# Two-tile attention steps with 64x64 matmul tiles and whole-width loads of k and v

### Which function is being tuned?

```python
scores = scale * np.matmul(q_c, k_c.transpose(0, 1, 2, 4, 3))     # 8 x 8 x 9 blocks of 64 x 64
scores = scores - np.max(scores, axis=-1, keepdims=True)
attn = np.exp(scores)
attn = attn / (np.sum(attn, axis=-1, keepdims=True) + 1e-09)
out = np.matmul(attn, v_c)
...
x = out as 4608 tokens x 512
logits = x @ phi                                                  # 32 slots
d = softmax of logits over the tokens;  slot_input = d.T @ x
h = np.maximum(slot_input[e] @ w1[e], 0.0);  slot_out[e] = h @ w2[e]      # 8 experts
x = softmax of logits over the slots @ slot_out
h = np.maximum(np.maximum(x @ w1, x @ w2), x @ w3)
return h @ w_out
```

### What does the change do?

A step now takes two tiles. q, k and v come in one transfer of 128 partitions each; there are no zero halves. Scores and values use 64x64 tiles of the array: 32 matmuls of 64 columns in a step, the two heads of a pair in two row tiles, into two PSUM banks. The other operations of the stage work on 1,024 columns instead of 512. x is normalised by VectorE out of `pair_x`, transposed back into `pair_x`, and copied out by ScalarE. The zeroing by VectorE and GpSimd is gone, the loop over groups is unrolled, the order of operations on every engine is another, and the arena is 9 instead of 10 quanta, of which 6 (three expert units instead of five) can be refilled early.

```diff
-        bank = [ctx.enter_context(nc.psum_tensor(f"bank{i}", [P, 512], F32)) for i in range(8)]
-        arena = sb("arena", [P, 10 * QW])
+        pair_s, pair_t, pair_x = (ctx.enter_context(nc.psum_tensor(f"pair_{n}", [P, 1024], F32)) for n in "stx")
+        bank = [t[:, 512 * i:512 * i + 512] for t in (pair_s, pair_t, pair_x) for i in range(2)]
+        arena = sb("arena", [P, 9 * QW])
-        EARLY = RING + 10 * QW // UNIT
+        EARLY = RING + 6 * QW // UNIT
...
-                for e in range(2):
-                    sp.dma_start(k_bd[u][64 * e:64 * e + 64, e].rearrange("p c g t -> p (c g t)"),
-                                 kT[2 * g + u, 64 * e:64 * e + 64, :]).then_inc(qk_in[u], 16)
+                sp.dma_start(k_sb[u].rearrange("p c g t -> p (c g t)"), kT[2 * g + u]).then_inc(qk_in[u], 16)
...
-            sp.wait_ge(h1_half, 6)
...
+            def scores(i, u, g):
+                pe.wait_ge(qk_in[u], 32 * (g + 1))
+                wait(pe, shifted, i)
+                for c in range(4):
+                    for pair in range(4):
+                        at = 256 * (c // 2) + CHUNK * pair
+                        for e in range(2):
+                            h = 64 * (c % 2)
+                            mm = pe.matmul(bank[e][h:h + 64, at:at + CHUNK],
+                                           q_sb[u][64 * e:64 * e + 64, c, pair, :],
+                                           k_sb[u][64 * e:64 * e + 64, c, pair, :],
+                                           start=True, stop=True, tile_position=(64 * e, h))
                 mm.then_inc(s_done, 1)
...
+            def values(i, u, g):
+                pe.wait_ge(v_in[u], 16 * (g + 1))
+                pe.wait_ge(pT_sb, i + 1)
+                wait(pe, xT_in_sb, i)
...
+                            mm = pe.matmul(bank[4 + e][h:h + 64, at:at + CHUNK],
+                                           probT[64 * e:64 * e + 64, 4 * (c // 2) + pair, h:h + 64],
+                                           v_sb[u][64 * e:64 * e + 64, c, pair, :],
+                                           start=True, stop=True, tile_position=(64 * e, h))
...
+            def part_logits(i):
+                pe.wait_ge(xT_in_sb, i + 1)
+                wait(pe, l_in_sb, i)
                 for b in range(DB):
...
+                    mm = pe.matmul(ps_lT[32 * b:32 * b + 32, :].rearrange("p (t n) -> p t n", t=2), phi_sb[:, b, :],
+                                   xT[:, :, b, :], start=True, stop=True, tile_position=(0, 32 * b))
...
             def body(g, par):
+                for k in range(2):
+                    i = 2 * g + k
...
                     if exists(i - 2):
+                        values(i - 2, k, g - 1)
                     if exists(i):
                         scores(i, k, g)
+                    if exists(i - 1):
+                        turn_probs(i - 1, (k - 1) % 2)
                     if exists(i - 3):
+                        sum_logits(i - 3)
+                    if exists(i - 2):
+                        turn_x(i - 2, (2 * par + k - 2) % 4)
+                    if k == 1 and has_group(g - 2) and not (isinstance(g, int) and g - 2 == GROUPS - 1):
                         dispatch(g - 2, par)
+                    if exists(i - 2):
+                        part_logits(i - 2)
...
+                dve.tensor_tensor(x_sb[slot].rearrange("p (n e d) -> p e n d", n=8, e=2),
+                                  pair_x[:, :].rearrange("p (e n d) -> p e n d", e=2, n=8),
+                                  rowinv[k][:, :].rearrange("p (n e) -> p e n", e=2).unsqueeze(3)
+                                  .to_broadcast([P, 2, 8, DH]),
                                   ALU.mult).then_inc(x_in_sb, 1)
```

More of the change, by code:

```diff
@@ L85, in soft_moe_kernel @@
         y_sb = [ring_part(512) for _ in range(4)]
+        g_raw = ring_part(FB * 384).rearrange("p (f n) -> p f n", f=FB)
+        g_part = [ring_part(384) for _ in range(2)]
+        m1, m2, h32 = ([ring_part(512) for _ in range(2)] for _ in range(3))
+        assert later[0] <= (4 * EXPERTS - EARLY) * UNIT
         later[0] = (4 * EXPERTS - EARLY) * UNIT
@@ L90, in soft_moe_kernel @@
                             for _ in range(2))
[L91 to L96, removed]
+        assert later[0] <= RING * UNIT
+        work = sb("work", [P, 6032])
         place = [0]
@@ L101, in here, with x_tile @@
             return work[:, place[0] - words:place[0]]
[L104 to L108, removed]
+        xT = here(2 * D).rearrange("p (t b n) -> p t b n", t=2, b=DB)
+        logitT = here(2 * P)
+        place[0] = work.shape[1] - 4 * 2 * D
+        x_sb = [here(2 * D) for _ in range(4)]
+        def x_tile(n):
+            return x_sb[n // 2][:, n % 2 * D:n % 2 * D + D]
         place[0] = 0
@@ L127, in soft_moe_kernel @@
         sel = sb("sel", [P, 4, SLOTS])
[L128 to L131, removed]
+        rowmax = [sb(f"rowmax{i}", [P, 16]) for i in range(2)]
+        rowsum = sb("rowsum", [P, 16])
+        rowsume = sb("rowsume", [P, 16])
+        rowinv = [sb(f"rowinv{i}", [P, 16]) for i in range(2)]
         logits_all = sb("logits", [P, TILES * SLOTS])
@@ L172, in soft_moe_kernel @@
         unscale = sb("unscale", [P, 1])
[L175 to L183, removed]
+        ps_lT = bank[6][:, 0:2 * P]
+        ps_l = bank[6][:, 2 * P:2 * P + 2 * SLOTS].rearrange("p (t s) -> p t s", t=2)
+        ps_acc = bank[7]
+        ps_acc_half = [bank[7], bank[3]]
+        ps_si = bank[6][:, 0:DB * SLOTS].rearrange("p (b s) -> p b s", b=DB)
         ps_h1 = [bank[0], bank[4]]
@@ L282, in soft_moe_kernel, with exists @@
         block = ctx.enter_context(nc.Block())
-        def exists(t):
-            return not isinstance(t, int) or 0 <= t < TILES
+        def exists(i):
+            return not isinstance(i, int) or 0 <= i < QUANTA
         def wait(eng, s, n):
@@ L293, in groups @@
         def groups(eng, body):
[L296 to L302, removed]
+            for g in range(GROUPS + 2):
+                body(g, g % 2)
         def has_group(g):
@@ L313, in load_qk @@
             def load_qk(g, u):
-                wait(sp, s_done, 4 * g + 2 * u - 2)
+                wait(sp, s_done, 2 * g + u - 1)
                 sp.dma_start(q_sb[u].rearrange("p c g t -> p (c g t)"), qT[2 * g + u]).then_inc(qk_in[u], 16)
-                for e in range(2):
-                    sp.dma_start(k_bd[u][64 * e:64 * e + 64, e].rearrange("p c g t -> p (c g t)"),
-                                 kT[2 * g + u, 64 * e:64 * e + 64, :]).then_inc(qk_in[u], 16)
+                sp.dma_start(k_sb[u].rearrange("p c g t -> p (c g t)"), kT[2 * g + u]).then_inc(qk_in[u], 16)
             def load_v(g, u):
[L321 to L324, removed]
+                wait(sp, x_done, 2 * g + u - 1)
+                sp.dma_start(v_sb[u].rearrange("p c g t -> p (c g t)"), v[2 * g + u]).then_inc(v_in[u], 16)
             def prefetch(n):
@@ L330, in _ @@
             load_qk(0, 0)
+            load_qk(0, 1)
             load_v(0, 0)
[L332 to L339, removed]
+            prefetch(0)
+            load_qk(1, 0)
+            load_v(0, 1)
+            prefetch(1)
+            load_qk(1, 1)
+            for g in range(1, GROUPS - 1):
+                for u in range(2):
+                    load_qk(g + 1, u)
+                    prefetch(2 * g + u)
+                    load_v(g, u)
+            load_v(GROUPS - 1, 0)
             load_v(GROUPS - 1, 1)
-            last_reads = [(s_done, TILES - 2), (s_done, TILES), (s_done, TILES), (x_done, TILES - 2), (x_done, TILES)]
+            last_reads = [(s_done, QUANTA - 1), (s_done, QUANTA), (x_done, QUANTA)]
             for n in range(RING, EARLY):
@@ L383, in _ @@
         def _(pe):
[L384 to L397, removed]
-                mm.then_inc(s_done, 1)
@@ L400, in turn_probs @@
[L400 to L406, removed]
-                mm.then_inc(pT_done, 1)
[L409 to L423, removed]
-                mm.then_inc(x_done, 1)
@@ L426, in turn_x @@
-            def turn_x(t, slot):
-                pe.wait_ge(x_in_sb, t + 1)
-                wait(pe, xT_in_sb, t)
-                for b in range(DB):
[L430 to L439, removed]
-                mm.then_inc(lT_done, 1)
@@ new lines, in turn_probs @@
+            def turn_probs(i, u):
+                pe.wait_ge(exped, i + 1)
+                wait(pe, pT_sb, i)
+                for n in range(8):
+                    mm = pe.transpose(pair_t[:, P * n:P * n + P], prob[u][:, P * n:P * n + P], ident[:, :])
+                mm.then_inc(pT_done, 1)
+            def values(i, u, g):
+                pe.wait_ge(v_in[u], 16 * (g + 1))
+                pe.wait_ge(pT_sb, i + 1)
+                wait(pe, xT_in_sb, i)
+                for c in range(4):
+                    for pair in range(4):
+                        at = 256 * (c // 2) + CHUNK * pair
+                        for e in range(2):
+                            h = 64 * (c % 2)
```

(176 more changed lines are left out.)

55 lines of the change are left out of this document (19 added, 36 removed).

### What did one profiled run look like?

How to read it: one execution, slowest core, us unless ns; L and a number is a source line. 1 busy time by engine, 2 the same in 40 slices (tenths; PEclk the granted TensorE clock), 3 DMA queues, 4 the chain that set the end, 5 groups by cost and what they waited for, 6 DMA issues and landing times.

```text
span 434.9 us, 9191 instructions
## 1 busy us (share of the span) xinstructions
PE 393.8 (91%) x3310; PEld 220.2 (51%) x3310; DVE 241.8 (56%) x535; ACT 183.6 (42%) x338; POOL 74.7 (17%) x84
## 2 busy tenths in 40 slices
PE   6879788698868699999999979999999999999997
PEld 3656566576646576644443223444444444444444
DVE  5857667576746477853756865453443444434410
ACT  1434344254424344531154645455445445454432
POOL 6000000000000000000000034443334334333320
PEclk9998989899989699999999989999999999999999
DMA  8999999979999979997999201011111111111122
GB/s 217 286 278 242 257 245 261 258 222 279 257 244 241 245 216 270 314 393 274 401 421 399 81 2 48 25 50 72 50 49 48 48 72 48 48 72 48 48 74 72
DMA packets 21369, 78.02 MB, mean 179 GB/s; under 512 B 3296, under 2 KB 3552, under 8 KB 17248
## 3 DMA queue, kind: packets, MB, share of 16 engines
q1 hardware_dynamic: 21344, 77.67, 58.9%
HBM read 68.22 MB, written 9.44 MB: 179 GB/s over the span
## 4 chain that ended last, share of the span: by engine, by line
PE 67%; DMA 18%; SPq 5%; DVE 4%; issue 2%; ACT 2%; POOL 1%; DVEq 0%; ACTq 0%
PE bank L640 30%; DMA arena<-kT 18%; PE bank L623 7%; PE bank L421 6%; PE bank L395 5%; PE bank L546 3%; PE bank L574 3%; PE bank L430 3%; SPq L323 2%; DVE w_max L910 2%; PE bank L405 2%; PE bank L446 2%; PE bank L453 1%; SPq L317 1%; PE bank L438 1%
## 5 line engine op out<-in xcount | busy, mean ns | idle before, releaser
L640 PE MATMUL bank<-ring 128*128 128x512 f16 x630 | 145.9, 381 | 3.7 <-POOL ring L1177 3.6
L640 PEld LDWEIGHTS bank<-ring 128*128 128x128 f16 x630 | 61.3, 98 | 80.1 <-issue 6.9
L938 DVE SCALAR_TENSOR_TENSOR ring<-bank,ring 128x512 f32<-128x512 f32 x54 | 37.3, 692 | 83.2 <-ACT ring L1074 83.0
L1177 POOL TENSOR_TENSOR ring<-ring 128x512 f16<-128x512 f32 x54 | 62.4, 1156 | 109.4 <-ACT ring L1080 102.0
L395 PE MATMUL bank<-arena 128*64 128x128 f32 x576 | 41.8, 291 | 29.4 <-DMA arena<-kT 29.4
L1080 ACT CAST ring<-ring 128x512 f16<-128x512 f32 x54 | 33.2, 616 | 55.3 <-DVE ring L946 55.3
L987 ACT COPY work<-bank 128x512 f32<-128x512 f32 x36 | 21.1, 585 | 72.6 <-PE bank L430 72.5
L395 PEld LDWEIGHTS bank<-arena 128*64 128x64 f32 x576 | 32.9, 143 | 36.6 <-DMA arena<-kT 30.5
L725 DVE TENSOR_REDUCE rowmax<-bank 128x8 f32<-128x512 f32 x36 | 24.9, 690 | 45.1 <-PE bank L395 45.1
L623 PE MATMUL bank<-work,logits 128*128 (+1 forms) x162 | 44.2, 382 | 1.4 <-DVE ring L946 0.9
L1074 ACT ACTIVATE ring<-bank 128x512 f32<-128x512 f32 x54 | 32.2, 596 | 28.5 <-PE bank L623 28.5
(11 more groups left out here) (120 smaller groups left out, 374.3 us busy)
## 6 DMA issues: line engine op xcount, KB each, us to landing
ring<-experts SPq DMA_DIRECT2D x27, 1024.0 KB, 13.1
arena<-qT SPq DMA_DIRECT2D x18, 512.0 KB, 6.3
arena<-kT SPq DMA_DIRECT2D x36, 256.0 KB, 8.1
arena<-v SPq DMA_DIRECT2D x36, 256.0 KB, 6.3
out<-ring SPq DMA_DIRECT2D x35, 256.0 KB, 2.0
arena<-experts SPq DMA_DIRECT2D x5, 1024.0 KB, 9.3
arena<-w SPq DMA_DIRECT2D x12, 384.0 KB, 14.0
work<-wout SPq DMA_DIRECT2D x1, 1024.0 KB, 7.1
```

The source lines that it names most:

```text
L640: mm = pe.matmul(bank[6 + m % 2][:, :], left, right, start=(r == 0), stop=(r == 3 * FB - 1))
L938: dve.scalar_tensor_tensor(m2[f % 2], bank[3 - 3 * (f % 2) + 1][:, :], H_DOWN, m1[f % 2], ALU.mult, ALU.max).then_inc(m2_done, 1)
L1177: pool.tensor_tensor(h_lo[par][:, f, :], h32[f % 2], h_hi[par][:, f, :], ALU.subtract)\
```

### What were the times without the change?

| what | before |
|---|---|
| median of three runs | 438.11 us |
| the profiled execution | 434.9 us span |
| TensorE matmul busy | 393.8 us (91%) |
| VectorE busy | 241.8 us (56%) |
| ScalarE busy | 183.6 us (42%) |
| GpSimd busy | 74.7 us (17%) |
| bytes moved | 78.02 MB, 179 GB/s over the span |
| chain that ended last | PE 67%, DMA 18% (all of it kT), SPq 5%, DVE 4% |

### Faster or slower?

The kernel now needs 4.3% less time.

The changed kernel takes 416.8 us (median of four runs, 413.32 to 418.71) against 437.51 us for the kernel before on the same chip: 0.9565 of it, 95% interval 0.9461 to 0.9669. That is 20.7 us faster. The profiled execution has a span of 416.9 us against 434.9.

What follows compares the result with a forecast made beforehand. Half-width loads, not memory, were taken to hold up TensorE in the attention stage. Terms: -25 loads, -5 partial logits, -4 clock, +12 copy wait, +5 expert units, 64x64 tiles unchanged: -17 us, about 421 us, range 403 to 446.

Steps and rivals of the forecast that it cites:

- Half-width loads are slow, not the memory; 25 us: Attention stage: half-width loads, not memory, cause TensorE's 29.4 us of load waits; whole-width loads save some 25 us.
- The partial logits of two tiles in one go; 5 us: Attention stage: 256 columns at once instead of twice 0.43 us save about 0.3 us in each of 18 steps, 5 us.
- The partial logits wait for ScalarE's copy of two tiles; 12 us: Attention stage: a wait of about 1.1 us for the copy of x, covered in half the steps, adds 12 us.
- Two expert units fewer loaded early; 5 us: Before the expert stage: three units start instead of five; two of 1 MB at 400 GB/s add 5 us.
- 64 passes of half the columns take 2.2 us, as now: Attention scores, and values again: passes streaming half as long in two row tiles take about 2.2 us a step, no change.
- The other operations of TensorE cost what they did: Attention stage: unstated assumption; the sum has no term for TensorE's transposes or the sum of the partial logits.
- A pass keeps 68 ns because weight loads set the pace; 490 us: Rival for scores and values: 4.3 us each a step, 76 us over 18 steps, about 490 us; no chance of its own.
- Less idling gives the clock back; 4 us: Attention stage: granted clock 0.96 against 1.00 later; less idling gives perhaps 4 us.

### Why was the prediction right?

The prediction was 421 us, the kernel takes 416.8. The sign and the place were right; that the sum came out so near was luck. It had TensorE busy for some 9 us less in the attention stage (shorter partial logits, a higher clock) and idle for 13 us less (25 us of load waits gone, 12 us of a new wait). Measured, TensorE was busy for 29.9 us less and idle for 4.9 us more. The two errors, of 21 and 18 us, nearly cancel, and the stage is 25.0 us shorter where 22 were forecast.

**The main cause.** The change removes two limits of the attention stage at once, and both are needed for the gain. The loads of k and v by 64 partitions kept the DMA full at some 250 GB/s, and TensorE waited 29.4 us for them; wide loads reach 402 GB/s and leave 4.3 us. With the half-width loads put back alone, the kernel took 462.9 us: 46 us lost. And scores and values on 64x64 tiles, alternating between the two row halves of the array, take 1.39 us for 64 passes where two tiles took 2.18 us. With the same matmuls in an order that stays on one tile, they took 2.51 us and the kernel 454.7 us: 33 to 41 us lost. Either loss is more than the whole gain of 20.7 us. The losses are not the shares of the two parts, since each of these kernels is in its part worse off than the kernel before: 2.51 us against 2.18, and an attention stage that ends 21.9 us later. Neither part was put into the kernel before by itself, so what each would bring there alone is not shown.

Point by point:

- *Half-width loads are slow, not the memory; 25 us.* Right. Idle time that k and v loads ended fell from 29.4 to 4.3 us. With only these loads changed, the DMA moved 284 GB/s against 402 from 6 to 30 us, its engines equally full. The Trainium skill, "SBUF — State Buffer", section "Can I just issue two DMAs to hit both halves?", says that two transfers on the two halves serialize and that only one transfer over all 128 partitions uses all ports. The rates agree with it; no view shows the ports.
- *The partial logits of two tiles in one go; 5 us.* About right: 0.64 us a step instead of 2 x 0.43, 4 us in 18 steps.
- *The partial logits wait for ScalarE's copy of two tiles; 12 us.* Right: 11.7 us, in 11 waits of up to 1.1 us. The working, 1.1 us in half of 18 steps, gives 10 and not 12; two more steps waited than it had.
- *Two expert units fewer loaded early; 5 us.* Right in size: the expert stage is 5.8 us longer, with a wait of 4.05 us for a unit that it didn't have before. No run loaded five units early to show that this is the cause.
- *64 passes of half the columns take 2.2 us, as now.* This step failed. They take 1.39 us, 22 ns a pass instead of 68, and TensorE's busy time for scores and values fell by 22 us. I halved the streaming time and doubled the number, and gave the two row tiles no more overlap than the two column tiles had before. In the order that stays on one tile the passes take 2.51 us. That order also stays in one PSUM bank, so whether row tile or bank matters is open, and so is how much of it is weight loads that hide.
- *The other operations of TensorE cost what they did.* Also wrong, and not in the sum: by the profile's lines the two transposes fell from 49.0 to 42.2 us in the stage, the sum of the partial logits from 15.4 to 10.4 us.
- *A pass keeps 68 ns because weight loads set the pace; 490 us.* Refuted by the 22 ns. By its own working, 76 us on top of 421, it would have been 497 us.
- *Less idling gives the clock back; 4 us.* Wrong in sign. The granted clock was 0.83 to 0.94 from 30 to 150 us, against 0.87 to 1.00 before. The sum had no term for stops of TensorE with nothing to wait for. They come to 12.5 us in the stage, and passes after one of them ran at 2.28 us instead of 1.39, at a granted clock of 0.51.

The stops are tied to places in TensorE's unrolled program, and not to its length alone. They stand in front of the same instructions in runs with other timing. With half of the score and value matmuls issued twice they came to 27.8 us; with the matmuls in the order that stays on one tile, a program as long as the changed kernel's but with slower passes, to 5.0 us. The kernel before, where most of TensorE's attention program is a loop, shows none in the stage. With the program of six groups made a loop, those over 0.3 us end within the loop's first round, a step behind it takes 6.8 us instead of 8.5 at a clock of 1.00 instead of 0.88, and the kernel takes 406.6 us; ahead of that it stops for 10.3 us, more than the changed kernel there. That these are instructions arriving late is the reading that fits all of it, and the profile's queue of instruction transfers goes along with the unrolled length (17 packets before, 31 after, 40 with the doubled matmuls, 21 with the loop); no view shows the late arrival itself. The Trainium skill, "Runtime: NRT & Kernel Launch", section "Instruction fetch mechanics", says that crossing a block of instructions is mostly hidden and that kernels prefer unrolling. If the stops are late instructions, this case differs: six stops of 1.2 to 3.0 us in unrolled code, none over 0.3 us in the later rounds of a loop.

So the stage's 25.0 us are 29.9 us of TensorE's work less 4.9 us of idle time more: 25.1 us of load waits went, and the wait for ScalarE's copy (11.7 us), the stops (12.5 us) and some 6 us of smaller waits came. The expert stage gave back 5.8 us.

What stays open: with half-width loads the changed kernel is some 25 us slower than the kernel before, with as many transfers of q, k and v. Its DMA is busy in the stage for about as long as before (187 against 185 us) but idle for some 26 us instead of 6. The loop in TensorE's program didn't change that (461.4 us); stops turned into waits for v. The order of the loads, v behind an expert unit instead of ahead of q and k, wasn't tried alone.

### What carries over to other kernels?

Where the DMA is full at a rate well below what another stage reaches, look at the partitions of its transfers before its bytes. The order of small matmuls on several array tiles matters: here neighbours on different row tiles and in different PSUM banks took 1.39 us for 64 passes, and the same matmuls in runs on one tile 1.8 times as long. Unrolling a dense TensorE loop can bring stops that no releaser explains; the same instruction stopping in runs of different timing gives them away. A sum that comes out right is checked term by term: here two errors of about 20 us hid each other.

### What did the runs show that was not expected?

- Passes of 64 columns on 64x64 tiles ran at 22 ns each when neighbours alternated between row tiles (64 in 1.39 us), and at 39 ns in runs of eight on one tile (2.51 us), at full clock in both.
- An unrolled TensorE program lost 12.5 and 13.9 us in two profiles of the changed kernel, in stops of up to 3.05 us, and 27.8 us with 5476 instead of 4324 passes; with the loop it lost 10.7 us, nearly all before the loop's second round, and ran at a granted clock of 1.00 from 87 to 141 us.
- Loads by halves cost this order of work 46 us, nearly twice the 25.1 us of TensorE's idle time that wide loads took away.
